# First MLP in three passes of two blocks, its first products by seven half-block products in place of eight, and eight head pairs computed ahead of it

### Which function is being tuned?

```python
x = _attn_ref(q, k, v, mem_k, mem_v)          # softmax(q k / 8) v per chunk, to [3072, 512]
h = x @ w_in                                  # 512 -> 2048
r = np.maximum(h, 0.0)
x = (s * (r * r) + b) @ w_out                 # 2048 -> 512
g = x @ w_gate                                # 512 -> 1536
out = (g / (1.0 + np.exp(-g)) * (x @ w_val)) @ w_out2
```

### What was edited?

The first MLP takes two blocks at a time, in three passes of eight steps. A step makes two hidden tiles of each of the two blocks by seven products of half blocks, as the second MLP does, with sums added up on VectorE. Its y products go to two PSUM banks, and VectorE adds them to sums in SBUF in every step. ScalarE does relu, square, scale and high part of a tile. The weights are loaded, summed and split step by step in pass one and stored to DRAM; the passes after that load the parts from there. Eight pairs, those of blocks 0 and 3, come ahead of pass one, eight more go between the products of pass one, and the last eight into pass two. There the exponential of a pair is eight activations with a bias for the maximum, where it was a subtraction on VectorE and one activation. x goes to the seven products in seven parts, each with a high and a low half.

```diff
+NP1, NP2 = NF1 // 2, NF2 // 2
+PASSES = NB // 2
+NSTEP1, NSTEP = PASSES * NP1, PASSES * NP2
...
+FIRST_ORDER = [1, 2, 6, 7, 5, 4, 3]
+BANK = {1: 0, 2: 0, 6: 1, 7: 2, 4: 2, 5: 3, 3: 3}
+STEP1 = [1, "y", 6, "y", 2, "y", 7, "y", 5, "y", 4, "y", 3, "y", "y"]
+PLACES = len(STEP1)
...
+SCORES_AT = [9 + 12 * i for i in range(PAIRS_OF_PASS)]
+EXP_AFTER, SUM_AFTER, T_AFTER, O_AFTER = 3, 5, 8, 10
...
+def pair_at(j, place, after=0):
+    if j < 2 and place - after in SCORES_AT:
+        return PAIRS_OF_PASS * (j + 1) + SCORES_AT.index(place - after)
+    return None
...
+            def store_y(j, i):
+                side, d = i // NT, i % NT
+                sp.wait_ge(out1_added, NY * (NP1 * (j + 1) - 1) + i + 1)
+                sp.dma_start(x2[j + side * PASSES][:, d * TB:(d + 1) * TB], acc[:, side, d, :]).then_inc(y_stored[side], 16)
...
+            def load_in1(n):
+                pool.wait_ge(in1_ready, 7 * (n - 1))
+                if n < NP1 + 2:
+                    pool.wait_ge(w1_in_stored[n % 2], 16 * NP1 // 2)
+                pool.dma_start(wp[n % 2][:, :, :, :], w1_in[n % NP1]).then_inc(w1_in_here[n % 2], 16)
...
+            def product(bank, weights, q, adds):
+                at = W_PART[q] * P
+                for k in range(2):
+                    hi, lo = (weights[:, k, i, at:at + P] for i in range(2))
+                    nc.tensor.matmul(bank, hi, xp_hi[q][:, k, :], start=(k == 0 and not adds), stop=False,
+                                     skip_group_check=True)
+                    nc.tensor.matmul(bank, hi, xp_lo[q][:, k, :], start=False, stop=False, skip_group_check=True)
+                    last = nc.tensor.matmul(bank, lo, xp_hi[q][:, k, :], start=False, stop=(k == 1),
+                                            skip_group_check=True)
                 return last
...
+            def in1_product(n, q):
+                j, p = n // NP1, n % NP1
+                if n < NP1:
+                    pe.wait_ge(unit_lo_ready, 4 * n + 2)
+                else:
+                    pe.wait_ge(w1_in_here[n % 2], 16 * ((n - NP1) // 2 + 1))
+                if p == 0:
+                    wait_x_parts(pe, j, q)
+                if q == 2:
+                    pe.wait_ge(p1_taken1, n + 1)
+                elif q in (4, 3):
+                    pe.wait_ge(in1_taken, taken1_count(n, {4: "U3", 3: "C22"}[q]))
+                elif n == 0:
+                    pe.wait_ge(o_taken, {1: 5, 6: 5, 7: 6, 5: 6}[q])
+                elif q == 1:
+                    pe.wait_ge(relu_ready, 4 * (n - 1) + 1)
+                else:
+                    pe.wait_ge(in1_taken, taken1_count(n - 1, {6: "U2", 7: "C21", 5: "C12"}[q]))
+                product(in1_ps[BANK[q]], wp[n % 2], q, q in (2, 4, 3)).then_inc(in1_ready, 1)
+            def out1_product(n, i):
+                side, d, at = i // NT, i % NT, NY * n + i
+                pe.wait_ge(g_split, 4 * n + (3 if side == 0 else 4))
+                if n < NP1:
+                    pe.wait_ge(unit_lo_ready, 4 * n + 4)
+                else:
+                    pe.wait_ge(w1_out_here[n % 2], 16 * ((n - NP1) // 2 + 1))
+                if at < 2:
+                    pe.wait_ge(o_taken, 7)
+                else:
+                    pe.wait_ge(out1_added, at - 1)
+                bank = out1_ps[at % 2]
+                for ff in range(2):
+                    hi, lo = (wo[:, n % 2, part, ff, d * P:(d + 1) * P] for part in range(2))
+                    nc.tensor.matmul(bank, hi, m_hi[:, n % 2, side, ff, :], start=(ff == 0), stop=False)
+                    nc.tensor.matmul(bank, hi, m_lo[:, n % 2, side, ff, :], start=False, stop=False)
+                    last = nc.tensor.matmul(bank, lo, m_hi[:, n % 2, side, ff, :], start=False, stop=(ff == 1))
+                last.then_inc(out1_ready, 1)
...
             idle_work(2, first_ps[0][:, 1, :])
             transposes(1, first_ps[1])
+            outputs(1, first_ps[1][:, 0, :])
+            first_scores(4)
             transposes(2, first_ps[2])
-            outputs(1, first_ps[1][:, 0, :])
+            outputs(2, first_ps[2][:, 0, :])
+            first_scores(5)
             transposes(3, first_ps[3])
-            outputs(2, first_ps[2][:, 0, :])
-            for k in range(2):
-                for f in range(2):
-                    first_tile(f, k)
             outputs(3, first_ps[3][:, 0, :])
-            for k in range(2, NPAIR):
-                for f in range(2):
-                    first_tile(f, k)
-            for t in range(NB):
-                mlp1_block(t, t < NB - 1)
+            first_scores(6)
+            first_scores(7)
+            transposes(4, first_ps[0])
+            outputs(4, first_ps[0][:, 0, :])
+            transposes(5, first_ps[1])
+            outputs(5, first_ps[1][:, 0, :])
+            in1_product(0, 1)
+            transposes(6, first_ps[2])
+            outputs(6, first_ps[2][:, 0, :])
+            in1_product(0, 2)
...
+            for n in range(NSTEP1):
+                j, p = n // NP1, n % NP1
+                outs, products = 0, 0
+                for at, what in enumerate(STEP1):
+                    place = PLACES * p + at
+                    a = pair_at(j, place)
+                    if a is not None:
+                        pe.wait_ge(o_taken, a)
+                        scores(a, att_ps)
+                    a = pair_at(j, place, T_AFTER)
+                    if a is not None:
+                        transposes(a, att_ps)
+                    a = pair_at(j, place, O_AFTER)
+                    if a is not None:
+                        outputs(a, att_ps[:, 0, :])
+                    if what == "y":
+                        if n:
+                            out1_product(n - 1, outs)
+                            outs += 1
+                    else:
+                        if n or products >= 2:
+                            in1_product(n, order_of(n)[products])
+                        products += 1
             for n in range(NSTEP):
-                i = 0
...
+            def exp(a):
+                act.wait_ge(shift_ready, a + 1)
+                for i in range(2 * NPACK):
+                    part = s_of(a)[:, i * GK:(i + 1) * GK]
+                    last = nc.scalar.activation(part, part, ACT.Exp, bias=row_max[:, a % 4, i:i + 1], scale=SCALE)
+                last.then_inc(exp_ready, 1)
...
+            def take_p1(n):
+                act.wait_ge(in1_ready, in1_count(n, 1))
+                act.wait_ge(g_split, 4 * n)
+                nc.scalar.copy(h[:, 0, :], in1_ps[0]).then_inc(p1_taken1, 1)
+            def tile(n, at):
+                to = h[:, [3, 1, 2, 0][at], :]
+                side, ff = [(0, 0), (1, 1), (0, 1), (1, 0)][at]
+                if at == 0:
+                    act.wait_ge(in1_ready, in1_count(n, 2))
+                    if n:
+                        act.wait_ge(g_split, 4 * (n - 1) + 1)
+                else:
+                    act.wait_ge(in1_taken, taken1_count(n, ["C22", "C21", "C12"][at - 1]))
+                nc.scalar.activation(to, to if at else in1_ps[0], ACT.Relu).then_inc(relu_ready, 1)
+                act.wait_ge(relu_ready, 4 * n + at + 1)
+                nc.scalar.activation(to, to, ACT.Square).then_inc(square_ready, 1)
+                act.wait_ge(square_ready, 4 * n + at + 1)
+                nc.scalar.activation(to, to, ACT.Identity, bias=sb_col[:, 1:2], scale=sb_col[:, 0:1]).then_inc(g_ready, 1)
+                act.wait_ge(g_ready, 4 * n + at + 1)
+                if n >= 2:
+                    act.wait_ge(out1_ready, NY * (n - 1))
+                nc.scalar.copy(m_hi[:, n % 2, side, ff, :], to).then_inc(g_hi_ready, 1)
...
+            take_o(0, first_ps[0])
+            take_pt(1, first_ps[1])
+            take_o(1, first_ps[1])
+            first_exp(4)
+            take_pt(2, first_ps[2])
+            take_o(2, first_ps[2])
+            first_exp(5)
+            take_pt(3, first_ps[3])
+            take_o(3, first_ps[3])
+            unit_high(0)
+            first_exp(6)
+            x_high(0, 1)
+            unit_high(1)
+            first_exp(7)
+            take_pt(4, first_ps[0])
+            take_o(4, first_ps[0])
+            take_pt(5, first_ps[1])
+            take_o(5, first_ps[1])
+            x_high(0, 2)
+            take_p1(0)
+            for a in (6, 7):
+                take_pt(a, first_ps[a % 4])
+                take_o(a, first_ps[a % 4])
+            act.wait_ge(sb_in, 16)
+            for q in (6, 7):
+                x_high(0, q)
+            unit = NU1
+            for n in range(NSTEP1):
+                j, p = n // NP1, n % NP1
+                coming = p == NP1 - 1
+                for at in range(PLACES):
+                    place = PLACES * p + at
+                    a = pair_at(j, place, EXP_AFTER)
+                    if a is not None:
+                        exp(a)
+                    a = pair_at(j, place, T_AFTER)
+                    if a is not None:
```

(181 more changed lines are left out.)

930 lines of the change are left out of this document (410 added, 520 removed).

### What did one profiled run look like?

How to read it: one execution, slowest core, us unless ns; L and a number is a source line. 1 busy time by engine, 2 the same in 40 slices (tenths; PEclk the granted TensorE clock), 3 DMA queues, 4 the chain that set the end, 5 groups by cost and what they waited for, 6 DMA issues and landing times.

```text
span 1168.6 us, 16578 instructions
## 1 busy us (share of the span) xinstructions
PE 1152.6 (99%) x6432; PEld 941.8 (81%) x6432; DVE 604.5 (52%) x875; ACT 436.3 (37%) x705; POOL 319.3 (27%) x310
## 2 busy tenths in 40 slices
PE   7999999999999999999999999999999999999998
PEld 6788888888888888888887888887888887788887
DVE  4554433453343434333257665566565657566665
ACT  5654544554454455444353222223122223222211
POOL 3644133203313221420034511114431114111110
PEclk9999999999999999999999999999999999999999
DMA  8443344434533543430316444445744444444442
GB/s 259 142 120 95 100 149 158 149 132 152 176 128 140 174 151 110 167 116 36 140 58 214 163 162 158 159 163 198 265 151 152 151 152 171 174 162 162 162 162 108
DMA packets 44140, 176.64 MB, mean 151 GB/s; under 512 B 5024, under 2 KB 5408, under 8 KB 36384
## 3 DMA queue, kind: packets, MB, share of 16 engines
q1 hardware_dynamic: 35136, 84.10, 21.5%
q0 software_dynamic: 7776, 84.94, 19.8%
q10 hardware_dynamic: 1152, 6.55, 1.4%
HBM read 134.68 MB, written 40.89 MB: 150 GB/s over the span
## 4 chain that ended last, share of the span: by engine, by line
PE 91%; DMA 3%; DVE 3%; ACT 1%; POOL 1%; issue 1%; ACTq 0%; DVEq 0%
PE ps L642 9%; PE ps L644 8%; PE ps L645 8%; PE ps L596 8%; PE ps L571 7%; PE ps L597 7%; PE ps L598 7%; PE ps L573 7%; PE ps L572 7%; PE ps L662 5%; PE ps L663 5%; PE ps L661 5%; PE ps L564 2%; PE ps L552 2%; PE ps L539 1%; DMA wv_parts<-w_in_scratch 1%
## 5 line engine op out<-in xcount | busy, mean ns | idle before, releaser
L1058 DVE TENSOR_TENSOR c_half<-ps,c_half 128x512 f32<-128x512 f32 x180 | 124.1, 690 | 78.3 <-PE ps L645 75.5
L1003 DVE TENSOR_SCALAR hid<-hid,sb_col 128x512 f32<-128x512 f32 x96 | 56.0, 583 | 196.0 <-ACT hid L808 196.0
L596 PE MATMUL ps<-hid_hi,w_hi 128*128 128x512 f32 x384 | 153.9, 401 | 1.6 <-DVE hid_lo L1011 1.6
L571 PE MATMUL ps<-x_hi,w_hi 128*128 128x512 f32 x384 | 152.5, 397 | 0.0
L597 PE MATMUL ps<-hid_lo,w_hi 128*128 128x512 f32 x384 | 150.3, 391 | 0.0
L573 PE MATMUL ps<-x_hi,w_lo 128*128 128x512 f32 x384 | 149.9, 390 | 0.0
L598 PE MATMUL ps<-hid_hi,w_lo 128*128 128x512 f32 x384 | 149.8, 390 | 0.0
L572 PE MATMUL ps<-x_lo,w_hi 128*128 128x512 f32 x384 | 149.7, 390 | 0.0
L453 POOL TENSOR_TENSOR y_sb<-stage,y_sb 128x896 fp32r<-128x896 f32 (+1 forms) x36 | 66.4, 1845 | 281.9 <-ACT y_sb L796 279.1
L470 POOL TENSOR_TENSOR sg<-c_half,sg 128x512 f32<-128x512 f32 x54 | 69.7, 1293 | 224.7 <-ACT sg L868 223.8
L806 ACT ACTIVATE hid<-ps 128x512 f32<-128x512 f32 x96 | 57.2, 596 | 179.2 <-PE ps L573 179.2
(11 more groups left out here) (99 smaller groups left out, 1902.1 us busy)
## 6 DMA issues: line engine op xcount, KB each, us to landing
wg_parts<-w_in_scratch POOLq DMA_DIRECT2D x18, 1792.0 KB, 8.9
wv_parts<-w_in_scratch POOLq DMA_DIRECT2D x18, 1792.0 KB, 7.5
w_in_scratch<-y_sb SPq DMA_DIRECT2D x48, 448.0 KB, 2.7
wo<-w_out_scratch POOLq DMA_DIRECT2D x18, 1024.0 KB, 5.2
stage<-w SPq DMA_DIRECT2D x68, 256.0 KB, 3.2
k_sb<-k_t SPq DMA_DIRECT2D x20, 384.0 KB, 4.3
v_sb<-v_t SPq DMA_DIRECT2D x20, 384.0 KB, 4.1
x_scratch<-y_sb ACTq DMA_DIRECT2D x6, 1024.0 KB, 3.9
```

Of the source, the lines that this page charges most:

```text
L571: nc.tensor.matmul(bank, hi, x_hi[:, k, :], start=(k == 0), stop=False)
L596: nc.tensor.matmul(y_ps[d], hi, hid_hi[:, f % 4, :], start=(f == 0), stop=False)
```

### What were the times without the change?

| | before |
|---|---|
| median of the runs | 1170.4 us |
| the profiled execution | 1170.5 us |
| its span | 1168.6 us |
| PE busy | 1152.6 us (99%) |
| DVE busy | 604.5 us (52%) |
| ACT busy | 436.3 us (37%) |
| POOL busy | 319.3 us (27%) |
| moved by DMA | 176.64 MB |

### What was expected?

It took the first MLP as bound by its count of matmuls: 35 us less work, begun 12 us later, 23 us gained, with 5 us allowed for waits, gives 1152 us. No range, but the other side ends near 1178 us.

### What happened to the run time?

Change in run time: +9.4%.

| | before | after |
|---|---|---|
| median of the runs | 1169.8 us | 1279.7 us |
| ratio, with its 95% interval | 1 | 1.094 (1.089 to 1.100) |
| span of the profiled execution | 1168.6 us | 1273.2 us |
| PE busy | 1152.6 us | 1157.1 us |
| mean granted clock of TensorE | 0.999 | 0.965 |

The kernel is 9.4% slower. The page of after: busy time, the granted clock in tenths by slices of the span, and the first matmul line of the products by seven.

A forecast was written before the change was run, and what follows sets the result against it.

The forecast's parts named there:

- The saving: First products of the first MLP: seven matmuls for eight, 144 fewer over three passes at 0.23 us, 33 us less.
- The head: Before pass one: ScalarE paces eight pairs, 3.6 us each, eighth out near 45 us, TensorE dense from about 62.
- The passes: Steps of the first MLP: ScalarE has 18 us of work in a 25 us step, 5 us of waits allowed.
- The other side: ScalarE's order: copies and probabilities behind tiles and exponentials, over 1.2 us in each of 24 steps, near 1178 us; slower 0.14.

### Why was the prediction wrong?

The prediction said 1152 us, faster with a chance of 0.78; the kernel took 1279.7.

The main cause: TensorE lost some 138 us more than before to waits, and to the lower clock that followed them, against 33 us of matmuls saved. In the new kernel each chain (softmax of a pair, hidden tile, weight unit, sum of y) hops between TensorE, ScalarE, VectorE and GpSimd, and its pieces stand in those engines' orders behind pieces of other chains that are themselves waiting. What the pairs and the weight units cost is shown by runs without them, and the two costs add up (94.6 and 27.8 us alone, 122.2 together); that it is their place in the orders is read from the traces, at the places named below. TensorE's idle time went from 16 to 116 us, though ScalarE was busy for 44% of the span and VectorE for 59%.

- The saving. It said that 144 matmuls at 0.23 us, 33 us, would go from the path. That was right: 336 groups of three were left of 384, and steps without pairs took 20.4 us for 90 matmuls, 0.227 us each.
- The head. It said that ScalarE paces eight pairs at 3.6 us each, the eighth out near 45 us, and that TensorE would be dense from 62. The eighth came out at 66.9 us and step 1 began at 100.8. Adding up ScalarE's busy time left out the ring: scores, maximum, exponential, normalising, transposes, copy, outputs, and a later pair's scores only then, since the PSUM banks and the orders of all engines tie the pairs to one another: the outputs of pairs 1, 2 and 3 start at 23.1, 29.8 and 37.1 us in the trace, some 7 us apart, and those of pair 4 only at 51.3. With pairs 4 to 7 left out the kernel took 1254.8 us and step 1 began at 76.9: four pairs cost 24 us, half of it TensorE's own work. The 33 us from the last outputs to step 1 stayed, splits of x and of step 1's weights one behind another: in the new kernel's trace TensorE waits in them 10.3 us for low parts of x and 4.5 us for those weights, and works at a granted clock of 0.70; no run took either away. Moving two exponentials back and one weight cast forward in ScalarE's order gave 1274.8 us, no difference that can be told; the wait moved to the next pair.
- The passes. This is the step that failed most: "I allow 5 us of waits", from ScalarE's 18 busy us in a step of 25. The 18 us were right (127.0 busy us in the 200.0 us of steps 1 to 7), but those steps took 28.6 us each: steps 1 to 15 of passes one and two lost 71 us. With the 16 pairs inside them left out the kernel took 1185.2 us, 94.6 less, where TensorE's work on those pairs is 49 us: they cost 46 us beyond their matmuls. With square and scale left out of the tiles it took 1238.2 us, and 33 of the 71 us were gone; with sums and normalising left out on VectorE, 1257.1 us and 18 us gone. In the trace the copy of a pair's transposes, ready at 147.4 us, runs at 153.1 behind two tiles and a cast. An engine's busy share says nothing of that: the copy takes 1.0 us and waits 5.7.
- What it did not name. The weights' split, spread over the steps, stands in ScalarE's order too, and a cast waits for the store of the unit before, up to 10.59 us at a time. With the casts moved to GpSimd the kernel took 1252.0 us, 27.8 less. And the y sums in SBUF have to be stored before the next pass may overwrite them; with pairs left out and casts moved, the second steps of passes two and three still took 28.3 us for 20.4, VectorE waiting 9.02 us for that store. The store was issued 11.6 us after its sum was done, behind stores of weight units in SyncE's order. Before, the sums stayed in PSUM, and a block's four banks were free as soon as ScalarE had copied them.
- The other side. Its rival was the right mechanism by name, copies behind tiles and exponentials in ScalarE's order, at 1.2 us a step. Those 15 steps lost 4.7 us each, and the head and the weight units came on top.

The pieces nearly add up. With pairs left out and casts moved the kernel took 1157.5 us. From before's 1169.6, less 33 us of matmuls and 49 of the pairs left out, 1088 would be left if no more were lost than before: 70 us are lost still. In its trace step 1 begins at 104.8 us, 51 later than the kernel before would have had that work done (36 us, and its own 18 of loss), and the second steps of passes two and three lose 8 us each: 67. No run had all causes removed, so whether the seven products pay without them is open.

ScalarE ran that copy, 5.7 us after its input was ready, when all that was issued before it had run. The Trainium skill says the same on the page "PSUM — Partial Sum Buffer", section "Engine vs sequencer instructions": the queues of ScalarE, VectorE and GpSimd are strictly first in, first out; the trace agrees, with those 5.7 us.

### What carries over to other kernels?

Count the matmuls for the gain, but price the change by chains: for each value that TensorE waits for, write down what stands before it in the order of every engine that it passes, and when those pieces can start. A tightly packed step, here with two PSUM banks for y and four ScalarE operations a tile, took 20.8 us with the pairs and casts out of its way and 28.6 with them, 3.5 of that the pairs' own matmuls; so work with waits of its own (a softmax, a cast that needs a store to finish) should not stand ahead of the tiles in the same order. Work moved ahead of the main loop has nothing beside it: there its whole chain counts, not its busy time.

### What did the runs show of the hardware?

The lower clock made each wait dearer. After TensorE had been idle for 6.76 us at 66.9 us its matmuls followed one another by 0.43 us, which is the 1.2 GHz level, where it is 0.23 us at 2.4 GHz; the mean granted clock of the head was 0.80. The kernel with pairs left out and casts moved had a mean of 1.00 in pass one, without a long gap.

VectorE was held up by GpSimd. Adding a constant to 128 x 8 values took 2.09 us at 142.92, in the time in which GpSimd subtracted 128 x 896 (142.87 to 144.98); the same operation took 0.17 us at other times. A split of 128 x 1024 took 1.22 us alone and 3.39 beside GpSimd's sums. The Trainium skill's page "SBUF — State Buffer", section "SBUF: two separate sides", tells of a port pair that GpSimd and, for some kinds of operation, VectorE take as an exclusive lock for a whole instruction; the trace agrees, the 2.09 us ending 0.03 us after GpSimd's instruction.

A cast of 128 x 896 took GpSimd 0.93 us (the median of 16, in the kernel with the casts moved) and ScalarE 0.94, though GpSimd's subtraction of the same size took 2.1.
